# Turning the finished output blocks on TensorE instead of VectorE in a two-layer fused kernel

**Profile.** The page is one execution under the profiler, slowest core; times in us unless marked ns, Lnnn a source line. Parts: engine busy times, 40 slices in busy tenths (PEclk is TensorE's granted clock), DMA queues, the critical chain, the costliest instruction groups (busy, mean ns, idle before and its releaser), DMA issues. The chain is left out here.

```text
span 836.3 us, 13054 instructions
## 1 busy us (share of the span) xinstructions
PE 830.2 (99%) x5134; PEld 809.4 (97%) x5134; DVE 553.6 (66%) x608; ACT 490.7 (59%) x698; POOL 315.1 (38%) x295
## 2 busy tenths in 40 slices
PE   9999999999999999999999999999999999999998
PEld 8689998999999999999999999999999999999998
DVE  4966666542234587768666676666677899778763
ACT  4976765554445444444445898887788745353432
POOL 5967687664545600000000485565454600000000
PEclk9999999999999999999999999999999999999999
DMA  8946686474556895454533346485546798755853
GB/s 188 219 107 228 209 252 189 148 241 150 194 179 209 299 377 220 161 217 159 220 125 101 118 151 217 168 267 175 197 165 215 267 395 267 217 192 175 245 129 76
DMA packets 128524, 167.83 MB, mean 201 GB/s; under 512 B 56656, under 2 KB 116432, under 8 KB 123856
## 3 DMA queue, kind: packets, MB, share of 16 engines
q1 hardware_dynamic: 82360, 156.08, 55.0%
q10 hardware_dynamic: 46104, 10.92, 6.2%
HBM read 96.21 MB, written 70.78 MB: 200 GB/s over the span
## 5 line engine op out<-in xcount | busy, mean ns | idle before, releaser
L1339 PE MATMUL ps<-xs,W 128*128 128x384 f32 x2304 | 407.9, 336 | 0.7 <-issue 0.4
L1339 PEld LDWEIGHTS ps<-xs,W 128*128 128x128 f32 x2304 | 398.5, 188 | 5.6 <-issue 4.4
L1357 PE MATMUL ps<-xs,Tm 128*128 128x384 f32 x1968 | 341.7, 334 | 0.2 <-DVE xs L1058 0.2
L1357 PEld LDWEIGHTS ps<-xs,Tm 128*128 128x128 f32 x1968 | 341.1, 188 | 0.5 <-issue 0.5
L813 ACT ACTIVATE xs<-ops 128x768 fp32r<-128x768 f32 (+1 forms) x148 | 111.8, 827 | 161.5 <-PE ps L1357 161.5
L649 POOL TENSOR_TENSOR ops<-ops 128x384 f32<-128x384 f32 x48 | 62.8, 1309 | 336.3 <-DVE ops L1130 255.3
L1058 DVE TENSOR_TENSOR xs<-ops,xs 128x768 fp32r<-128x768 f32 (+1 forms) x148 | 130.3, 941 | 0.0
L1110 DVE SCALAR_TENSOR_TENSOR ops<-ps,t_a 128x768 f32<-128x768 f32 x48 | 45.9, 956 | 100.0 <-ACT t_a L837 98.2
L835 ACT ACTIVATE t_a<-ps 128x768 f32<-128x768 f32 x48 | 39.1, 814 | 93.3 <-PE ps L1339 93.3
L1143 DVE TENSOR_TENSOR X<-ps,X 128x768 f32<-128x768 f32 x41 | 38.7, 955 | 69.2 <-PE ps L1357 69.2
L1125 DVE SCALAR_TENSOR_TENSOR ps<-ps,t_b 128x768 f32<-128x768 f32 x48 | 46.4, 966 | 31.4 <-ACT t_b L860 31.4
(11 more groups left out here) (92 smaller groups left out, 604.0 us busy)
## 6 DMA issues: line engine op xcount, KB each, us to landing
gops<-ops SPq DMA_DIRECT2D x48, 1344.0 KB, 5.9
ops<-gops SPq DMA_DIRECT2D x36, 1536.0 KB, 6.7
X<-gops SPq DMA_DIRECT2D x22, 384.0 KB, 6.4
w_raw<-in_moe_w_in_dram SPq DMA_DIRECT2D x16, 512.0 KB, 4.1
t_raw<-in_moe_w_out_dram SPq DMA_DIRECT2D x6, 1024.0 KB, 10.9
out_dram<-y_out ACTq DMA_DIRECT2D x88, 48.0 KB, 2.2
k_raw<-in_k_dram SPq DMA_DIRECT2D x8, 288.0 KB
q_raw<-in_q_dram SPq DMA_DIRECT2D x16, 144.0 KB, 6.5
```

Of the source, the lines that this page charges most:

```text
L1339: last = mm(banks[:, tb, :], W[:, slot, part, c, f * P:(f + 1) * P], x[:, x_part, at:at + TB], start=c == 0 and s == 0, stop=c == KC - 1 a ...
L1357: last = mm(banks[:, d, :], Tm[:, t, part, j, d * P:(d + 1) * P], g[:, g_part, at * TB:(at + 1) * TB], start=at == 0 and s == 0, stop=at = ...
```

**Old kernel.**

| | before |
|---|---|
| median of 3 runs | 840.1 us (838.38 to 840.42) |
| profiled execution, its own time | 838.38 us |
| span of the profile | 836.3 us |
| PE, DVE, ACT, POOL busy in the span | 830.2, 553.6, 490.7, 315.1 us |
| turns of an output block on DVE (`y_out<-X`) | 11, median 972 ns |
| output transfers of turned blocks (`out_dram<-y_out`, L885) | 88, 48.0 KB, issue median 491 ns |
| DMA packets | 128524, of them 56656 under 512 B |
| granted TensorE clock | 1.0 |

**Computes.**

```python
def reference(q, k, v, moe_w_in, moe_w_out, moe2_w_in, moe2_w_out):
    # attention with keys and values averaged over 8 positions; q: (4, 8, 576, 64)
    k_p = k.reshape(B, H, 72, 8, D).mean(axis=3)
    v_p = v.reshape(B, H, 72, 8, D).mean(axis=3)
    attn = softmax(q @ k_p.T / sqrt(D))
    x = (attn @ v_p) as 2304 x 512
    # layer 1: 512 -> 2048 -> 512
    h = x @ w_in
    g = where(h >= 1, h, where(h <= -1, 0, (h + 1) ** 2 / 4))
    x = g @ w_out
    # layer 2: the same shapes
    h = x @ w2_in
    g = maximum(h, 0) + log1p(exp(-abs(h)))
    return g @ w2_out            # 2304 x 512, float32
```

**Modification.** A finished block is no longer turned by VectorE in squares of 32x32 straight into `y_out`, and stored with 8 transfers of runs of 32 elements. TensorE turns it with six 128x128 transposes through the identity into a pair of PSUM banks, after the step that follows the block's own; ScalarE copies the banks to `y_out` in the order of the output, and one transfer with rows of 256 elements stores it. The turns take part in the rotation of the PSUM bank pairs, and the turn of step 19 stands between the first and the second of the last blocks.

```diff
         def block_bank(b):
-            banks = bank_pair(v_of_step[2 * STEPS - 1] + b // 2)
+            banks = bank_pair(v_of_turn[STEPS - 1]) if b == 2 else bank_pair(v_of_step[2 * STEPS - 1])
             return banks[:, b % 2, 0:DH]
...
                     v_of_step[layer * STEPS + m] = len(spent)
                     spent.append((y_added, y_count(layer, m)))
+                if layer == 1 and turns_after(m - 1):
+                    v_of_turn[m - 1] = len(spent)
+                    spent.append((y_copied, len(v_of_turn)))
...
+            def copy_y(m):
+                t = turn_number[m]
+                act.wait_ge(y_turned, t + 1)
+                if t >= OUT_BUFS:
+                    act.wait_ge(out_stored[t % OUT_BUFS], 16 * (t // OUT_BUFS))
+                nc.scalar.activation(y_out[:, t % OUT_BUFS, :, :].rearrange("p s (d x) -> p d s x", d=2),
+                                     bank_pair(v_of_turn[m]).rearrange("p d (s x) -> p d s x", x=P), ACT.Copy
+                                     ).then_inc(y_copied, 1)
             def store_out(m):
-                act.wait_ge(y_turned, t + 1)
+                act.wait_ge(y_copied, t + 1)
-                for d in range(2):
-                    for a in range(GROUPS):
-                        act.dma_start(rows[d, a], y[a * SQUARE:(a + 1) * SQUARE, d, :, :]).then_inc(out_stored[t % OUT_BUFS], 16)
+                act.dma_start(out[first:first + TB, n * DH:(n + 1) * DH].rearrange("(s p) d -> p s d", p=P),
+                              y_out[:, t % OUT_BUFS, :, :]).then_inc(out_stored[t % OUT_BUFS], 16)
...
                     if layer == 1 and turns_after(m - 2 - 1):
+                        copy_y(m - 2 - 1)
                         store_out(m - 2 - 1)
...
-            def turn_y(m):
-                t, (tb, n), i = turn_number[m], FINAL_OF[m // NT], m % NT
-                dve.wait_ge(y_added, y_count(1, m))
-                if t >= OUT_BUFS:
-                    dve.wait_ge(out_stored[t % OUT_BUFS], 16 * 2 * GROUPS * (t // OUT_BUFS))
-                nc.vector.transpose(y_out[:, t % OUT_BUFS, :, :].rearrange("p s c -> p (s c)").rearrange(
-                    "p (d t) -> p d t", d=2), x_block(i, tb, n)).then_inc(y_turned, 1)
...
-                    if layer == 1 and turns_after(m - 2) and m - 2 < STEPS - 1:
-                        turn_y(m - 2)
...
+            def turn_y(m):
+                (tb, n), i = FINAL_OF[m // NT], m % NT
+                banks = bank_pair(v_of_turn[m])
+                pe.wait_ge(*banks_free(v_of_turn[m]))
+                pe.wait_ge(y_added, y_count(1, m))
+                for d in range(2):
+                    for s in range(TB // P):
+                        last = nc.tensor.transpose(banks[:, d, s * P:(s + 1) * P],
+                                                   x_block(i, tb, n)[:, d, s * P:(s + 1) * P], ident[:, :])
+                last.then_inc(y_turned, 1)
...
                 for m in range(STEPS if layer == 0 else STEPS - 1):
                     product(layer, m)
+                    if layer == 1 and turns_after(m - 1):
+                        turn_y(m - 1)
             last_block(0)
+            turn_y(STEPS - 2)
             last_block(1)
             last_block(2)
```

More of the change, by code:

```diff
@@ L75 @@
 OUT_BUFS = 4
-SQUARE = 32
-GROUPS = P // SQUARE
 BLOCKS = TB // P
@@ L248, in build @@
         block_done, block_copied = sem("block_done"), sem("block_copied")
-        y_turned = sem("y_turned")
+        y_turned, y_copied = sem("y_turned"), sem("y_copied")
         out_stored = [sem(f"out_stored{i}") for i in range(OUT_BUFS)]
@@ L364, in build @@
         v_of_step = [0] * (2 * STEPS)
+        v_of_turn = {}
         spent = []
@@ L374, in build @@
                     spent.append((y_added, y_count(layer, m)))
+                if layer == 1 and turns_after(m - 1):
+                    v_of_turn[m - 1] = len(spent)
+                    spent.append((y_copied, len(v_of_turn)))
         def block_bank(b):
-            banks = bank_pair(v_of_step[2 * STEPS - 1] + b // 2)
+            banks = bank_pair(v_of_turn[STEPS - 1]) if b == 2 else bank_pair(v_of_step[2 * STEPS - 1])
             return banks[:, b % 2, 0:DH]
         LAST_ADDED = max(p for p in range(PRODUCTS - 1) for tb, n, _ in Y_OPS[p] if (tb, n) == Y_OPS[PRODUCTS - 1][0][2])
-        turn_number = {m: t for t, m in enumerate(m for m in range(STEPS) if turns_after(m))}
+        turn_number = {m: t for t, m in enumerate(v_of_turn)}
         LAST_FIRST = NT + NT - 1
@@ L548, in _ @@
             for o in range(OUT_BUFS):
-                sp.wait_ge(out_stored[o], 16 * 2 * GROUPS * sum(1 for t in range(len(turn_number) - 1) if t % OUT_BUFS == o))
+                sp.wait_ge(out_stored[o], 16 * sum(1 for t in range(len(turn_number) - 1) if t % OUT_BUFS == o))
             for b in range(BLOCKS):
@@ L874, in hi_t @@
                                          ).then_inc(t_hi, 1)
+            def copy_y(m):
[6 more added lines that the diff above has]
+                                     ).then_inc(y_copied, 1)
             def store_out(m):
                 t, (tb, n), i = turn_number[m], FINAL_OF[m // NT], m % NT
-                act.wait_ge(y_turned, t + 1)
+                act.wait_ge(y_copied, t + 1)
                 first = TT * i + TB * tb
-                rows = out[first:first + TB, n * DH:(n + 1) * DH].rearrange("(t j) (d a x) -> d a j t x", j=SQUARE, d=2, x=SQUARE)
-                y = y_out[:, t % OUT_BUFS, :, :].rearrange("p s c -> p (s c)").rearrange("p (d t x) -> p d t x", d=2, x=SQUARE)
-                for d in range(2):
-                    for a in range(GROUPS):
-                        act.dma_start(rows[d, a], y[a * SQUARE:(a + 1) * SQUARE, d, :, :]).then_inc(out_stored[t % OUT_BUFS], 16)
+                act.dma_start(out[first:first + TB, n * DH:(n + 1) * DH].rearrange("(s p) d -> p s d", p=P),
+                              y_out[:, t % OUT_BUFS, :, :]).then_inc(out_stored[t % OUT_BUFS], 16)
             def last_block(b):
@@ L892, in last_block @@
                 if t >= OUT_BUFS:
-                    act.wait_ge(out_stored[o], 16 * 2 * GROUPS * (t // OUT_BUFS))
+                    act.wait_ge(out_stored[o], 16 * (t // OUT_BUFS))
                 nc.scalar.activation(y_out[:, o, b, :], block_bank(b), ACT.Copy).then_inc(block_copied, 1)
@@ L1371, in last_block @@
                 elif b == 2:
-                    pe.wait_ge(*banks_free(v_of_step[m] + 1))
+                    pe.wait_ge(*banks_free(v_of_turn[STEPS - 1]))
                 for d in range(2):
```

**Predicted.** TensorE was taken to bound the kernel: 840.1 us plus 7.3 for eleven turns, less 0.6 at the end, gives 846.8. Some tenths for entering and leaving the transposes make the forecast 847.2 us, range 844.6 to 850.8.

**After the run.** The kernel now needs 0.78% more time.

The changed kernel took 847.02 us (median) against 840.1 us for the kernel before. The ratio is 1.0078, with a 95% interval of 1.0061 to 1.0094: slower by about 6.6 us. In two of the five timed runs of the changed kernel the chip was in its disturbed state (859.17 and 861.13 us); they do not enter the ratio, and the median of the other three is 846.50 us.

The account below looks back on a forecast made before the run.

Parts of the forecast that it names:

- TensorE bounds the stretch and has no slack: Second layer: TensorE sets the time, with 0.2 us idle before 1968 product matmuls and busy all 60 us of turning and storing.
- A transpose costs 0.11 us and not the 0.27 us that its row gives as its mean: Turns on TensorE: two like transposes took 0.22 us in a last block, so 66 at 0.11 us cost 7.3 us.
- The prediction's second reading: Attention transposes of 115 columns, read as groups of five: (9.2 / 13 - 0.27) / 4, about 0.11 us each.
- The waits and the bank rotation add nothing: Turns between products: sums were made during the product before and banks copied out a product earlier, so no wait is added.
- The relief of VectorE, ScalarE and the transfers is off the path: Output stretch: VectorE (44.9 us busy of 60) and ScalarE (26.9) have idle time, so taking work off them gains nothing there.
- small packets slow the matmuls: Rival for not slower: fewer small packets speed matmuls by 1% of 145 us, some 840 us; chance 0.04 within 0.3%.
- The end gives 0.6 us back, because one transfer replaces eight: Third last block: its copy began at 833.66, not 833.04, behind eight transfer issues; with one transfer this 0.6 us goes.
- Some tenths for entering and leaving the transposes: Around the turns on TensorE: some tenths of a us in all, bringing the sum from 846.8 to 847.2 us.

**Why the prediction was right.**

The main cause: TensorE was busy without a break, and the change gave it 66 more instructions of 0.11 us each. Counted from a common point shortly before the first turn, the kernel before needed 143.0 us to its last copy; the changed kernel 149.7 us; with every transpose done twice 157.0; with one transpose a turn instead of six 143.8; with the transposes alone, and VectorE's turns and the small transfers kept, 149.7; with the large transfers alone 142.4. All but the kernel before are 142.4 plus 0.11 times the transposes (66: 149.7; 132: 156.9; 11: 143.6; none: 142.4), to within 0.2 us; the kernel before had 0.6 us more at its end. Whole times say the same: adding the transposes alone gave a ratio of 1.0081, and the change itself 1.0078.

Point by point:

- *TensorE bounds the stretch and has no slack.* Right. Its product matmuls waited 0.2 us in all before and after, and a step with a turn grew from 8.32 to 8.98 us, by all of what was inserted.
- *A transpose costs 0.11 us and not the 0.27 us that its row gives as its mean.* Right, and the most valuable step. The group row says 272 ns an instruction, but the instructions overlap; two such transposes had taken 0.22 us in the chain that ended last before, and six took 0.66 us after. By the mean, 66 of them would have been 18 us. The prediction's second reading, of transposes of 115 columns in the attention, was grouped wrongly: the 64 of its row are sixteen groups of four, each with a fifth of 116 columns, and not about thirteen groups of five. The timeline of the kernel before has five in 0.66 us, the last of them 0.26 us long, so (0.66 - 0.26) / 4 = 0.10 us. That the wrong grouping also gave 0.11 was luck, and the sum did not hang on it. The Trainium skill, page "TensorE: Matmul & The Clock Gate", section "Part 4: PE-mode transpose", gives about 275 ns for a transpose of 128x128 bf16 inside a kernel. The 272 ns of one here, in float32, agrees with it as a duration; what a row of them adds to the kernel is 0.11 us each.
- *The waits and the bank rotation add nothing.* Right. With five of six transposes taken out and all the rest kept, a step with a turn took 8.44 to 8.46 us, which is the 8.32 us of its matmuls, 0.11 us for the transpose and 0.03 us at most for the rest. TensorE had no idle time before a transpose.
- *The relief of VectorE, ScalarE and the transfers is off the path.* Right. VectorE lost 12.1 us of busy time and 30800 packets went, and with the large transfers alone the kernel took 839.34 us beside 839.41 us, its steps unchanged at 8.32 us. This also removes the way in which the change could have ended faster or level, that small packets slow the matmuls. The prediction gave 840 us for that case, but its own terms, 1% of 145 us included, give 840.1 + 7.3 - 0.6 - 1.5 = 845.3 us.
- *The end gives 0.6 us back, because one transfer replaces eight.* It came back, but the reason was only part of it. With the large transfers alone the last copy started 0.02 us after TensorE's end and not 0.6 us. But with the transposes alone and the eight small transfers kept it also started 0.02 us after it: the turn between the last blocks gives ScalarE 0.66 us more, and the eight issues took 4.13 us in that execution and not 5.01. Either alone would have covered the 0.6 us (an estimate). The 5.01 us held one issue of 1.41 us where the others took 0.45 to 0.49. Without that one the kernel before would have had nothing to give back at its end, so the term is as large as one profiled execution made it. Whole times cannot tell: with the large transfers alone the ratio was 0.9995 (0.9983 to 1.0007).
- *Some tenths for entering and leaving the transposes* (0.4 us of the sum). Not found in the changed kernel: eleven turns took 11 x 0.66 us, and 6.65 us is the whole difference from the common point. With twelve transposes a turn, or one, there were 0.2 us in all that the transposes do not account for. The forecast of 847.2 us stands beside a measured 847.02 us, and the ratio of 1.0078 makes 846.7 of the 840.1 us, but this term and the 0.6 us at the end are smaller than what the timing tells apart (the interval of the ratio is 5.1 to 7.9 us), so the closeness of the two totals confirms neither and is partly luck.

Two profiled executions showed spans only 5.5 us apart, since one reached the turns of the second layer 1.15 us earlier than the other. That is no effect of the change: 1.14 us of it were there at an operand copy near 324 us (324.13 and 322.99 us), long before the first turn. Where in the first 324 us it arose is open.

**What to carry to other kernels.**

When one engine is busy all the time, expect work moved onto it to cost its full time, however much it relieves the others: here 12 us taken from VectorE, 77 transfer issues and 30800 packets bought 0.6 us at most, and 7.3 us on TensorE was paid in full. Price an inserted pipelined instruction by the spacing of its like, in kind and size, in a chain or a timeline, never by its mean duration, which was 2.5 times the cost here. Before counting on time won back from a queue, see whether one odd issue made it. Where the difference sought is below the scatter of whole executions, measure both traces from a common event near the place of the change.

**What the runs showed of the hardware.**

Among instructions of one kind, the spacing on TensorE followed the columns that stream. Product matmuls, on float32r operands, took 8.32 / 48 = 0.173 us for 384 columns and 2.88 / 24 = 0.120 us for 256: 0.45 and 0.47 ns a column. Transposes of float32 blocks took about twice that: 0.66 / 6 = 0.11 us for 128 columns, 0.85 ns a column. The attention of the kernel before has smaller ones. Two rows of PE's timeline and, under them, the weight loads of these lines (ns min/median/max, first and last start us, forms):

```profile
100.11 0.66 PE L1267 MATMUL ps<-ident,prob_one 115*72 115x115 f32 x5
100.60 0.66 PE L1216 MATMUL ps<-ident,q_one 96*128 96x96 f32 x6
```

```profile
L1267 PEld LDWEIGHTS ps<-ident,prob_one x80: 113/114/117, 66.3 to 189.3; 115*72 115x72 f32 x64, 116*72 116x72 f32 x16
L1216 PEld LDWEIGHTS ps<-ident,q_one x48: 138/140/143, 52.8 to 168.3; 96*128 96x128 f32 x48
```

By the means of their groups the last of the five is 0.26 us long and the last of the six 0.246 us, so the spacings are (0.66 - 0.26) / 4 = 0.10 us for 115 columns and (0.66 - 0.246) / 5 = 0.083 us for 96, again 0.86 or 0.87 ns a column. The weight load before each does not set this pace: the transposes of 96 columns load 128 columns, as those of the changed kernel do, and are still 0.03 us closer together, while those of 115 columns load only 72 and are further apart. The Trainium skill, page "TensorE: Matmul & The Clock Gate", section "LDWEIGHTS (loading the stationary operand)", puts the ns of a load at its number of columns divided by 1.2; for 128 columns that is an estimate of 0.107 us. It lies near the 0.11 us of a transpose here, but it is no floor under the spacing: those with the same load were 0.083 us apart. In a transpose the block's rows are as many as its streaming columns, and products and transposes differ in data type as well as in kind, so these rows do not tell which of the two sets the pace.
